# Expert slots: row buffers for every slot, row loads three slots ahead, and the slot loop written out

## What was changed

There is a row buffer for every slot (`x_all`, 22 of them) in place of two. Three loads are issued ahead of the slots, and slot s issues the load of slot s+3 directly from `get_i`, without waiting for a buffer and without a copy of the index; the load comes ahead of the slot's store, and the slot ends with a wait for it. It is issued whether or not slot s+3 is used. Each engine's slot loop is written out for all 19 slots, with static addresses in place of a loop register; slots from 12 on stand each under its own condition. The copy `put_now` stays.

```diff
--- before.py
+++ after.py
@@ -51,6 +51,7 @@
 KE = DE // P
 SLOTS = (TOK + NE * (P - 1)) // P
 NSL = SLOTS + 3
+AHEAD = 3
 
 SURE = TOK // P
 OFF_LIST = 4096.0
@@ -205,11 +206,10 @@
         run_f = sb("run_f", [1, NSL], F32)
         run_f1 = sb("run_f1", [1, NSL], F32)
         tab = sb("tab", [1, 4, NSL], I32)
-        get_now = sb("get_now", [P, 2], I32)
         put_now = sb("put_now", [P, 2], I32)
         assert place[0] <= after_x, (place[0], after_x)
         place[0] = after_x
-        x_slot = [sb(f"x_slot{z}", [P, DM], F32) for z in range(2)]
+        x_all = sb("x_all", [P, NSL, DM], F32)
         xs_hi = [sb(f"xs_hi{z}", [P, KT, P], F32R) for z in range(2)]
         xs_lo = [sb(f"xs_lo{z}", [P, KT, P], F32R) for z in range(2)]
         h_slot = sb("h_slot", [P, DE], F32)
@@ -309,7 +309,6 @@
         places_done = sem("places_done")
         lists_done = sem("lists_done")
         table_done = sem("table_done")
-        get_copied = sem("get_copied")
         put_copied = sem("put_copied")
         pool_waits = sem("pool_waits")
         x_got = sem("x_got")
@@ -341,16 +340,13 @@
 
 
             def if_used(s):
-                return lambda: engine.If(s < used)
-
-            with engine.Fori(0, (SURE - 2) // 2) as k:
-                for z in range(2):
-                    slot(k * 2 + z, z, nullcontext, nullcontext)
-            with engine.Fori((SURE - 2) // 2, (SLOTS + 1) // 2) as k:
-                with engine.If(k * 2 < used):
-                    slot(k * 2, 0, if_used(k * 2 + 1), if_used(k * 2 + 2))
-                    with engine.If(k * 2 + 1 < used):
-                        slot(k * 2 + 1, 1, if_used(k * 2 + 2), if_used(k * 2 + 3))
+                if s < SURE:
+                    return nullcontext
+                return lambda: engine.If(used > s)
+
+            for s in range(SLOTS):
+                with if_used(s)():
+                    slot(s, s % 2, if_used(s + 1), if_used(s + 2))
 
         block = ctx.enter_context(nc.Block())
 
@@ -554,37 +550,30 @@
                 split_weights(q, False)
                 hold()
 
-            def fetch(z, index):
+            def fetch(s, index):
                 pool.indirect_dma_start(
-                    out=x_slot[z][:, :], out_offset=None, in_=y_rows,
+                    out=x_all[:, s, :], out_offset=None, in_=y_rows,
                     in_offset=bass.IndirectOffsetOnAxis(ap=index, axis=0),
                     bounds_check=TOK - 1, oob_is_err=False).then_inc(x_got, 16)
-
-            def gather(s, z):
-
-
-                pool.wait_ge(x_got, s * 16)
-                pool.wait_ge(x_turned, s - 1)
-                hold()
-                nc.gpsimd.tensor_copy(get_now[:, z:z + 1], get_i[:, ds(s, 1)]).then_inc(get_copied, 1)
-                pool.wait_ge(get_copied, s - 1)
-                hold()
-                fetch(z, get_now[:, z:z + 1])
 
             pool.wait_ge(gets_known, 1)
             pool.wait_ge(y_stored, 16 * STEPS)
             hold()
-            fetch(0, get_i[:, 0:1])
-            pool.wait_ge(x_got, 16)
-            hold()
-            fetch(1, get_i[:, 1:2])
+            for s in range(AHEAD):
+                if s:
+
+                    pool.wait_ge(x_got, s * 16)
+                    hold()
+                fetch(s, get_i[:, s:s + 1])
+            pool.wait_ge(x_got, AHEAD * 16)
             pool.wait_ge(table_done, 1)
             pool.wait_ge(puts_known, 1)
             used = pool.value_load(tab[0:1, 3, 0:1], min_val=SURE, max_val=SLOTS)
 
             def slot(s, z, follows, second):
-                with second():
-                    gather(s + 2, z)
+                if s + AHEAD < SLOTS:
+                    hold()
+                    fetch(s + AHEAD, get_i[:, s + AHEAD:s + AHEAD + 1])
 
                 pool.wait_ge(stored, s * 16)
                 hold()
@@ -597,6 +586,8 @@
                     out=out, out_offset=bass.IndirectOffsetOnAxis(ap=put_now[:, z:z + 1], axis=0),
                     in_=y_slot[z][:, :], in_offset=None,
                     bounds_check=TOK - 1, oob_is_err=False).then_inc(stored, 16)
+                if s + AHEAD < SLOTS:
+                    pool.wait_ge(x_got, (s + AHEAD + 1) * 16)
 
             over_slots(pool, used, slot)
             pool.wait_ge(stored, used * 16)
@@ -1417,7 +1408,7 @@
                 if not first:
                     pe.wait_ge(xs_lo_done, s)
                 for k in range(KT):
-                    last_mm = nc.tensor.transpose(ps[:, 4, P * k:P * k + P], x_slot[z][:, P * k:P * k + P], ident)
+                    last_mm = nc.tensor.transpose(ps[:, 4, P * k:P * k + P], x_all[:, s, P * k:P * k + P], ident)
                 last_mm.then_inc(x_turned, 1)
 
             def product1(s, z, first, between=None):
```

## What the kernel has to compute

```python
def _moe2_ref(x, modality_id, w_gate, modality_bias, w1, w2):
    N, D = x.shape                      # 1536, 512; E = 8 experts, F = 1024
    logits = x @ w_gate + modality_bias[modality_id]
    e_idx = np.argmax(logits, axis=1)
    probs = softmax(logits)
    gate_w = probs[np.arange(N), e_idx]
    out = np.zeros((N, D))
    for e in range(E):
        mask = e_idx == e
        h = np.maximum(x[mask] @ w1[e], 0.0)
        out[mask] = gate_w[mask, None] * (h @ w2[e])
    return out

def reference(**kwargs):
    attn_out = _attn_ref(...)           # 2 x 8 heads, 768 positions, head dimension 64
    x = attn_out.transpose(0, 2, 1, 3).reshape(1536, 512)
    x = _moe_ref(x, w_in, w_out, s, b)  # relu(x @ w_in)**2 * s + b, then @ w_out; 2048 wide
    return _moe2_ref(x, ...)
```

## Baseline

| what | value |
|---|---|
| time, median of 3 runs | 770.29 us (770.01 to 770.37) |
| profiled execution, span | 767.3 us |
| TensorE busy | 716.3 us (93%) |
| VectorE / ScalarE / GpSimd busy | 439.7 / 322.3 / 263.4 us |
| slot stretch 685.7 to 699.2 us | TensorE busy 12.50 of 13.50 us, granted clock 1.00 |
| slot stretch 669.7 to 685.7 us | TensorE busy 14.03 of 16.00 us, granted clock 0.89 |

### Profiler output for the unedited kernel

The page is one execution under the profiler, slowest core; times in us unless marked ns, Lnnn a source line. Parts: engine busy times, 40 slices in busy tenths (PEclk is TensorE's granted clock), DMA queues, the critical chain, the costliest instruction groups (busy, mean ns, idle before and its releaser), DMA issues.

```text
span 767.3 us, 12413 instructions
## 1 busy us (share of the span) xinstructions
PE 716.3 (93%) x3809; PEld 594.8 (78%) x3809; DVE 439.7 (57%) x795; ACT 322.3 (42%) x635; POOL 263.4 (34%) x277
## 2 busy tenths in 40 slices
PE   6899999999999999999999999999937998988995
PEld 2478888888888887888888888888836777777774
DVE  0499999999999965457446446543366211341110
ACT  0087777877777842222212222231224232442221
POOL 1645776677567740035008004400001121131111
PEclk9999999999999999999999999999967999999999
DMA  9722311311331110003001100011045511011010
GB/s 297 237 66 62 79 51 54 92 59 51 92 98 73 48 63 1 0 2 110 0 1 55 55 0 0 1 56 56 0 167 181 215 41 41 27 41 41 28 42 14
DMA packets 22094, 49.84 MB, mean 65 GB/s; under 512 B 3088, under 2 KB 5264, under 8 KB 22064
## 3 DMA queue, kind: packets, MB, share of 16 engines
q1 hardware_dynamic: 19008, 42.34, 16.9%
q0 software_dynamic: 2080, 6.56, 2.5%
q10 hardware_dynamic: 976, 0.56, 0.3%
HBM read 43.16 MB, written 6.55 MB: 65 GB/s over the span
## 4 chain that ended last, share of the span: by engine, by line
PE 77%; DMA 7%; DVE 6%; issue 5%; ACT 2%; POOL 1%; SPq 1%; POOLq 0%; ACTq 0%; DVEq 0%
PE ps L1197 8%; PE ps L1216 7%; PE ps L1361 6%; PE ps L1362 6%; PE ps L1363 6%; PE ps L1343 5%; PE ps L1345 5%; PE ps L1344 5%; DMA x_slot<-y_rows,get_now 4%; PE ps L1230 4%; PE ps L1231 4%; PE ps L1472 3%; PE ps L1474 3%; PE ps L1473 3%; PE ps L1170 2%
## 5 line engine op out<-in xcount | busy, mean ns | idle before, releaser
L621 ACT ACTIVATE probs<-ps,neg_max 128x768 f32<-128x768 f32 x96 | 87.0, 907 | 55.1 <-DVE neg_max L830 55.0
L685 ACT ACTIVATE relu<-ps 128x512 f32<-128x512 f32 x48 | 28.7, 598 | 190.6 <-PE ps L1345 190.6
L839 DVE TENSOR_TENSOR pt_lo<-ps,pt_hi 128x384 fp32r<-128x384 f32 x192 | 98.6, 548 | 5.1 <-ACT pt_hi L632 3.0
L632 ACT ACTIVATE pt_hi<-ps 128x384 fp32r<-128x384 f32 x192 | 86.4, 498 | 25.3 <-PE ps L1216 15.2
L1216 PE MATMUL ps<-cst,probs 128*128 128x128 f32 x576 | 92.2, 277 | 1.7 <-DVE pt_lo L839 0.9
L830 DVE TENSOR_REDUCE neg_max<-ps 128x1 f32<-128x768 f32 x96 | 90.7, 945 | 0.0
L1216 PEld LDWEIGHTS ps<-cst,probs 128*128 128x128 f32 x576 | 69.6, 145 | 10.0 <-DVE pt_lo L839 6.3
L1361 PE MATMUL ps<-wo_hi,g_hi 128*128 128x512 f32 x192 | 76.0, 396 | 0.7 <-DVE xt_lo L907 0.7
L1363 PE MATMUL ps<-wo_hi,g_lo 128*128 128x512 f32 x192 | 75.5, 393 | 0.0
L1362 PE MATMUL ps<-wo_lo,g_hi 128*128 128x512 f32 x192 | 75.4, 393 | 0.0
L1343 PE MATMUL ps<-xt_hi,wi_hi 128*128 128x512 f32 x192 | 75.1, 391 | 0.0
(11 more groups left out here) (159 smaller groups left out, 1500.2 us busy)
## 6 DMA issues: line engine op xcount, KB each, us to landing
w_raw<-w SPq DMA_DIRECT2D x16, 512.0 KB, 6.8
raw_k<-kT SPq DMA_DIRECT2D x32, 192.0 KB, 3.3
raw_q<-qT SPq DMA_DIRECT2D x32, 192.0 KB, 3.5
wi_raw<-w_in SPq DMA_DIRECT2D x4, 1024.0 KB, 5.0
wo_raw<-w_out SPq DMA_DIRECT2D x4, 1024.0 KB, 5.1
pair_raw<-qT SPq DMA_DIRECT2D x8, 384.0 KB, 8.6
pair_raw<-kT SPq DMA_DIRECT2D x8, 384.0 KB, 14.1
raw_v<-v SPq DMA_DIRECT2D x16, 192.0 KB, 2.4
```

Of the source, the lines that this page charges most:

```text
L839: nc.vector.tensor_tensor(pt_lo[c % 2][sl], unit(tt, h).rearrange("p (k q) -> p k q", k=3), pt_hi[c % 2][sl].bitcast(F32), ALU.subtract).t ...
```

## Expected

TensorE was taken to set the expert stage's pace, except at waits for rows; 770.3 - 9.9 (waits) - 0.7 (stretched matmuls) + 0.6 (early loads, unused slots) = 760.3 us, range 757.0 to 763.5 us.

## On the chip

New time over old: 0.9861, so faster.

| | before | after |
|---|---|---|
| time, median of the runs timed together | 770.33 us (770.01 to 773.28, 4 runs) | 759.01 us (756.54 to 760.69, 4 runs) |
| profiled execution, span | 767.3 us | 755.9 us |
| TensorE busy | 716.3 us (93%) | 713.7 us (94%) |

The ratio is 0.9861, 95% interval 0.9832 to 0.989: faster, by 1.4%, which is clear of the noise and less than 2%. The two profiles differ by 11.4 us, the medians by 11.3 us. The ratios given here are not the quotients of the medians beside them and can differ from these in the third digit (760.30 / 768.69 is 0.9891, where the ratio is 0.9867).

A forecast was written before the change was run, and what follows sets the result against it.

The forecast's parts named there:

- forecast sum of -10.0 us: Whole kernel: 9.9 us off for waits, 0.7 us off for stretched matmuls, 0.6 us added, from 770.3 to 760.3 us.
- The waits for rows, all to go: Expert stage: TensorE's waits for rows before transposes, 10.7 us in 9 slots, all vanish with loads three slots ahead.
- a deduction: Slot rounding the second expert's w2: 0.8 us taken from the 10.7 us of waits, leaving 9.9 us off.
- A new wait in the slot where w2 is rounded: Second expert's w2 slot: product 2 then waits some 0.8 us for the first half of hT_lo.
- The stretched matmuls: Behind the long wait, matmuls took 0.63 instead of 0.39 us each; half the busy-time difference, 0.7 us, counted as gain.
- The wait of 2.2 us in the last slot: Last slot: this TensorE wait was to stay, since nothing is left to cover it.
- 0.6 us for early loads and for unused slots: Start and end: two extra row loads meet weight transfers, six unused slots are stepped over; about 0.6 us added.
- The rival, that code fetched once stops TensorE: 13 slots: fetching or jumping stops TensorE a little over 0.9 us each, giving 772 us; given little, slower 0.04.

## Looking back

### Why the prediction was right, and which terms of it were off

**The main cause.** The kernel became faster because the loads of rows moved ahead of the previous slot's output. Before, TensorE waited for rows in nine slots, 10.7 us in all; after, in none. With only the loads moved and everything else as before (loops, two buffers, index copy), the kernel took 759.98 us beside 768.69 us (ratio 0.9872, 0.9828 to 0.9916), and a plain slot took 12.27 us in place of 13.4 us. With only the code written out it took 766.91 us (ratio 0.9972), and all nine waits stayed, 9.1 us in all. A run of its own thus shows each side. The two parts of the new load overlap, though: with loads two slots ahead, as before, but without the index copy and with a buffer for each slot, eight slots that took 107.03 us with the code written out alone took 101.17 us, where the kernel after takes 98.14 us. Leaving out the copy would have brought two thirds of the gain in these slots by itself.

The prediction said 760.3 us; 759.01 us was measured. The forecast sum of -10.0 us is near the -11.3 us, and near the -9.7 us against the later median of before, but its terms are not all right. The nearness is in part luck: between the two profiles 14.0 us went between the first and the last output copy (about 11.1 us for the waits, 1.6 us of clock, 1.3 us with the code written out), and 2.6 us came ahead of them and behind them; each of these was forecast smaller or not at all.

- **The waits for rows, all to go.** They did. But the forecast priced a wait at its idle time, 9.9 us in all after a deduction. With early loads alone 12.72 us went between the first and last output copy. Of these 1.6 us belong to the clock (14.09 us of TensorE work in the slot with the new w2, against 12.46 us in the same slot with the code written out alone, which has the same stall), so the waits were worth about 11.1 us, with the deduction already made. A stalled slot has more busy time too: 12.48 us in 13.38 us, against 12.27 us for the same work without the stall. The eight plain slots alone show it: they waited 8.8 us and became 10.3 us shorter. The step that failed is taking the row of the wait for its whole cost; a wait of 0.9 us cost 1.1 us.
- **A new wait in the slot where w2 is rounded.** The forecast was 0.8 us for the first half of `hT_lo`; it was 0.98 us after, and 1.15 us with early loads alone. ScalarE rounds four parts of w2 there before it can turn to the slot's own data, so the wait for rows had hidden a second wait. That slot gave back half of its 1.97 us.
- **The stretched matmuls.** 0.7 us was counted as half of a difference of 1.53 us, which would be 0.8 us. In the slot with the new w2 the granted clock was 0.89 before, and 1.00 in the profiles after, with the code written out alone and with early loads alone. Stretch by stretch, before: TensorE stood for 1.97 us up to 677.79 us, ran at 1.00 until 678.5 us, was at 0.50 (1.2 GHz) from 679.2 to 682.0 us, and at 1.00 (2.4 GHz) again from 682.5 us. The profile of before thus carries about 1.6 us more. But the idle time is not shown to be its cause: the written-out kernel still waited 1.74 us at the same place and its clock stayed at 1.00. Why the clock fell in that profile stays open.
- **The written-out code.** It had no gain in the sum; some 1.3 us came with it. With early loads in both, but the code written out and the index copy left out in one, the interval with the new w1 went from 13.66 to 13.27 us, the one with the new w2 from 13.67 to 13.44 us, and the last from 8.76 to 8.07 us. With the code written out and nothing else changed, the first of these went from 13.66 to 13.37 us and the last from 8.77 to 8.09 us, so most of it is the code. The wait of 2.2 us in the last slot, which the forecast said would stay, is 1.5 us in every written-out kernel. These are the places where ScalarE or VectorE is awaited; that the conditional steps ahead of their work were the loss is likely and not shown by itself: in the last slot ScalarE was idle for 0.76 us between the output copy and `hT_hi` before, and 0.17 us after.
- **0.6 us for early loads and for unused slots.** What the early loads cost stays open: from the first row transpose to the first output copy it was 25.21 us before (577.03 to 602.24) and 25.10 us after (578.16 to 603.26), with two more loads in that stretch, but 25.78 us in the profile with the code cut to 13 slots, which has the same loads, and 25.58 us with the code written out alone, which has none more. The end behind the last store's issue grew from 3.80 to 5.34 us. With the code cut to the 13 used slots it was 4.08 us, and 4.84 and 4.95 us in two other kernels with code for 19, so the unused slots cost 0.8 to 1.3 us; the term of 0.6 us was too small.
- **The rival, that code fetched once stops TensorE.** It did not: a plain slot of written-out code has 12.26 us busy in 12.26 us. Only at the end, where the engines step over six slots, is there a price, 0.8 to 1.3 us. The Trainium skill, "Runtime: NRT & Kernel Launch", section "Instruction fetch mechanics", says that fetching ahead is sequential and that a branch to code out of its window waits for it. The traces agree as to straight code, 12.26 us busy in 12.26 us; the longer end fits as well, but no run separates a wait for code from the cost of the branches themselves.
- **Not in the forecast:** the part ahead of the first slot differs from run to run. In the profile after, 0.9 us of the 1.02 us was there already when the first mask matmul began (25.99 us, against 25.10 us before), where both kernels do the same. In the other four changed kernels it began at 25.59 to 26.87 us. With one profile of each kernel, and that of before the earliest of six, scatter is likely but not shown.

### What to carry to other kernels

When a load is issued behind a store on an in-order queue, look for what it really needs: its buffer here was free before the output it stood behind, so issuing it one slot earlier gave nearly the whole gain with two buffers and the loops kept (759.98 us, against 759.01 us for the whole change). Price a wait in a pipelined engine by comparing the interval with one that has no wait, not by the idle time alone. Before you count a wait as removed, look for the second-latest producer of the same slot, since that sets what is left; and code written out for slots that may not be used is paid for at the end.

### What the runs showed of the hardware

- A short stall of TensorE cost about 0.2 us more than its idle time, whatever its length. With loads two slots ahead, in written-out code without the index copy, a slot had 0.19 us of idle time and was 0.40 us longer than one without; its busy time was 12.48 us against 12.27 us. In the kernel before, a slot with a wait of 1.60 us had the same 12.48 us. Part of it shows in the row transposes, 0.66 us when they follow a wait and 0.60 us when they don't; where the rest lies is not shown.
- GpSimd's copy of 128 indices took 0.20 us in plain slots and 1.08 us in the slot in which VectorE was taking the rest of w2 out of two operands in SBUF:

```profile
672.31 1.08 POOL L569 COPY get_now<-get_i 128x1 int32 x1
```

The Trainium skill, "SBUF — State Buffer", section "Who interferes with whom", says that a VectorE instruction with two SBUF inputs contends with a GpSimd instruction that reads SBUF. The trace agrees, 1.08 us against 0.20 us, and 1.00 and 1.09 us in the same slot of the two other kernels that have this copy (only the code written out, only the loads earlier). In the kernel before it stood on the path of the longest wait, 1.97 us. A copy beside VectorE's work is not always that slow: the index copy for the store, at 675.41 us in the same stretch, took 0.25 us. ScalarE was rounding w2 at the time of the slow copy too, and no run holds the two apart.
